# Block products of two batches merged into Strassen's seven, with the last heads moved earlier, in a fused attention and feed-forward kernel

**Profiler page.** The page is one execution under the profiler, slowest core; times in us unless marked ns, Lnnn a source line. Parts: engine busy times, 40 slices in busy tenths (PEclk is TensorE's granted clock), DMA queues, the critical chain, the costliest instruction groups (busy, mean ns, idle before and its releaser), DMA issues.

```text
span 1206.3 us, 16839 instructions
## 1 busy us (share of the span) xinstructions
PE 1195.9 (99%) x5907; PEld 1087.4 (90%) x5907; DVE 653.5 (54%) x1222; ACT 561.3 (47%) x1053; POOL 595.7 (49%) x542
## 2 busy tenths in 40 slices
PE   7999999999999999999999999999999999999998
PEld 6779999999999999999999999999999999999998
DVE  8951158888663477876652267877662111105610
ACT  8941145667541467666550257666662011105610
POOL 7969968879852356664326315764524100002221
PEclk8999999999999999999999999999999999999999
DMA  4569996687547677788668668887768665666663
GB/s 157 164 237 324 320 310 236 229 257 242 212 159 251 213 243 248 236 262 276 244 220 270 235 225 250 260 248 235 255 229 260 200 220 210 215 222 217 241 233 109
DMA packets 136787, 282.64 MB, mean 234 GB/s; under 512 B 50816, under 2 KB 59776, under 8 KB 136704
## 3 DMA queue, kind: packets, MB, share of 16 engines
q1 hardware_dynamic: 133104, 276.06, 68.7%
q10 hardware_dynamic: 3600, 5.51, 1.2%
HBM read 219.45 MB, written 46.40 MB: 220 GB/s over the span
## 4 chain that ended last, share of the span: by engine, by line
PE 95%; ACT 2%; DVE 2%; issue 1%; DMA 0%; SPq 0%; ACTq 0%
PE acc L913 27%; PE acc L914 27%; PE acc L912 27%; PE s_ps L809 3%; PE s_ps L810 3%; PE acc L864 2%; PE t_ps L884 2%; PE t_ps L886 1%; PE t_ps L846 1%; PE t_ps L830 1%; ACT prob L1103 1%; PE acc L902 1%; PE acc L904 1%; ACT prob L1096 0%; ACT h_lo_whole L1118 0%
## 5 line engine op out<-in xcount | busy, mean ns | idle before, releaser
L616 POOL TENSOR_SCALAR w_hi<-w_hi_whole 128x768 fp32r<-128x768 f32 (+1 forms) x84 | 77.6, 927 | 348.9 <-DMA w_hi_whole<-w 348.2
L912 PE MATMUL acc<-h_hi,w_hi 128*128 128x448 f32 x672 | 247.1, 368 | 0.0
L913 PE MATMUL acc<-h_lo,w_hi 128*128 128x448 f32 x672 | 245.7, 366 | 0.0
L914 PE MATMUL acc<-h_hi,w_lo 128*128 128x448 f32 x672 | 245.5, 365 | 0.0
L912 PE MATMUL acc<-x_hi,w_hi 128*128 128x448 f32 x576 | 211.0, 366 | 0.0
L913 PE MATMUL acc<-x_lo,w_hi 128*128 128x448 f32 x576 | 210.6, 366 | 0.0
L914 PE MATMUL acc<-x_hi,w_lo 128*128 128x448 f32 x576 | 210.6, 366 | 0.0
L914 PE MATMUL acc<-z_hi,w_lo 128*128 128x448 f32 x384 | 140.2, 365 | 0.0
L912 PE MATMUL acc<-z_hi,w_hi 128*128 128x448 f32 x384 | 140.2, 365 | 0.0
L913 PE MATMUL acc<-z_lo,w_hi 128*128 128x448 f32 x384 | 140.2, 365 | 0.0
L619 POOL TENSOR_TENSOR pt_lo<-pt_lo_whole,pt_hi 128x1344 fp32r<-128x1344 f32 x24 | 74.5, 3104 | 124.9 <-ACT pt_hi L1147 124.9
(11 more groups left out here) (150 smaller groups left out, 2129.4 us busy)
## 6 DMA issues: line engine op xcount, KB each, us to landing
w_lo<-w_pair SPq DMA_DIRECT2D x156, 384.0 KB, 3.9
w_hi<-w_pair SPq DMA_DIRECT2D x108, 384.0 KB, 3.7
w_lo_whole<-w SPq DMA_DIRECT2D x52, 384.0 KB, 4.0
w_pair<-w_lo SPq DMA_DIRECT2D x52, 384.0 KB, 4.4
qk_in_whole<-qk SPq DMA_DIRECT2D x37, 512.0 KB, 5.9
w_hi_whole<-w SPq DMA_DIRECT2D x48, 384.0 KB, 3.1
w_lo<-w_pair SPq DMA_DIRECT2D x36, 512.0 KB, 4.7
w_hi_whole<-w SPq DMA_DIRECT2D x36, 512.0 KB, 3.7
```

What stands on the lines that cost most here:

```text
L616: return e.tensor_scalar(out, in_, 1.0, 1.0, ALU.mult, ALU.mult)
L912: e.matmul(out[:, 0:S], w_hi[u % HI][:, wb, :], a_hi[:, kb, :], start=first, stop=False)
L913: e.matmul(out[:, 0:S], w_hi[u % HI][:, wb, :], a_lo[:, kb, :], start=False, stop=False)
L914: return e.matmul(out[:, 0:S], w_lo[u % LO][:, wb, :], a_hi[:, kb, :], start=False, stop=last)
```

**Old kernel.**

| what | value |
|---|---|
| median of 3 runs | 1207.94 us (1207.41 to 1209.23) |
| span of the profiled execution, and its time | 1206.3 us, first to last instruction on the core |
| TensorE busy | 1195.9 us (99%), 5907 matmuls |
| VectorE busy | 653.5 us (54%) |
| GpSimd busy | 595.7 us (49%) |
| ScalarE busy | 561.3 us (47%) |
| mean granted clock of TensorE | 0.997 of full |

**Task.**

```python
scores = cap * tanh((q @ k.T) / sqrt(64) / cap)
attn = softmax(scores)
x = attn @ v                            # heads side by side: (1792, 768)
h = sigmoid(x @ w_gate) * (x @ w_val)   # product 1: 768 -> 2 * 1536
z = h @ w_out                           # product 2: 1536 -> 768
h2 = z @ w_in                           # product 3: 768 -> 2048
y = (h2 * cos(h2)) @ w2_out             # product 4: 2048 -> 768
```

**Patch.** Products 3 and 4 of batches 2 and 3 no longer run at the end of each batch. Products 1 and 2 of both run first, and the two batches' results stand side by side as a matrix of 2 by 2 blocks (halves of the features by the two batches). Product 3 is then done by the Winograd form of Strassen's method: instead of eight block products there are seven, on sums and differences of the blocks of weights and of activations, and the result is put together by additions. Product 4 is treated in the same way, with the sums of its weights formed on GpSimd during batch 3 and stored to DRAM. In the joint product 3, GpSimd forms and splits the weights' sums, ScalarE rounds the rest, and VectorE does five additions for each unit beside the cosine's work; the unit's groups of TensorE are interleaved with those of the next. The heads of batch 3, which had two of three half units of products 1, 2 and 4 of batch 2, now have 31 of the 36 half units of products 1 and 2.

The diff, cut to its core:

```diff
+LAST_STEP_HALVES = {1: [n for n in range(4, 2 * U1) if n != 13], 2: list(range(2 * U2))}
...
+PLAIN = B - 2
+START = (0, UNITS, PLAIN * UNITS, PLAIN * UNITS + U1 + U2)
+TAIL = START[B - 1] + U1 + U2
+ZK, GK = KD // 2, KF2 // 2
+QUADS = U4 // 2
+SET = {5: 0, 6: ZK, 3: 2 * ZK, 7: 3 * ZK}
+ORDER4 = (1, 5, 2, 6, 3, 7, 4)
+BLOCK_OF = {1: (0, 0), 2: (0, 1), 4: (1, 1)}
+SUM_OF = {6: 0, 3: 1, 7: 2, 5: 3}
+GROUPS4 = len(ORDER4) * QUADS
+FORMS_OUT = ("11", "12", "22", "21")
+FORMS = ("11", "12", "22", "21")
...
-            for first in STEP_HALVES:
+            n, halves_of = -MOVED_AHEAD, STEP_HALVES if b < PLAIN else LAST_STEP_HALVES
+            for first in halves_of:
                 if first < stage:
-                    n += len(STEP_HALVES[first])
-            at = STEP_HALVES.get(stage, ())
+                    n += len(halves_of[first])
+            at = halves_of.get(stage, ())
...
+    third_order = [(0, 1), (0, 5)]
+    for unit in range(U3):
+        third_order += [(unit, 2), (unit, 3), (unit, 6), (unit + 1, 1), (unit, 7), (unit + 1, 5), (unit, 4)]
+    third_order = [(unit, i) for unit, i in third_order if unit < U3]
...
+    def banks3(j):
+        return (acc[2], acc[3], s_ps[:, 0, :]) if j % 2 == 0 else (s_ps[:, 1, :], acc[0], acc[1])
...
+            def sum_quad(j):
+                quad, out = quad_whole_of(j), s_whole[j % 2]
+                a11, a12, a21, a22 = [quad[:, n * ZK:(n + 1) * ZK, :] for n in range(4)]
+                s1, s2, s4, s3 = [out[:, n * ZK:(n + 1) * ZK, :] for n in range(4)]
+                if j == 0:
+                    all_heads_done(e)
+                elif j == 1:
+                    e.wait_ge(s_blockst, 64 * QUADS)
+                else:
+                    e.wait_ge(s_third, third_done(j - 2, 7))
+                e.wait_ge(*quad_loaded(j))
+                e.tensor_tensor(s1, a21, a22, ALU.add).then_inc(s_sum, 1)
+                e.tensor_tensor(s3, a11, a21, ALU.subtract).then_inc(s_sum, 1)
+                e.wait_ge(s_sum, 4 * j + 1)
+                e.tensor_tensor(s2, s1, a11, ALU.subtract).then_inc(s_sum, 1)
+                e.wait_ge(s_sum, 4 * j + 3)
+                e.tensor_tensor(s4, a12, s2, ALU.subtract).then_inc(s_sum, 1)
+                e.wait_ge(s_sum, 4 * j + 4)
+                for half in range(2):
+                    at = slice(2 * ZK * half, 2 * ZK * (half + 1))
+                    rounded(s_hi[j % 2][:, at, :], out[:, at, :]).then_inc(s_sumhi, 1)
+                    e.wait_ge(s_sumhi, 2 * j + half + 1)
+                    rest(s_lo[j % 2][:, at, :], out[:, at, :], s_hi[j % 2][:, at, :]).then_inc(s_sums, 1)
...
+            def split3(out, hi, lo, a_hi, a_lo, first, last, goes_on):
+                e.matmul(out[:, 0:S], hi, a_hi, start=first, stop=False, skip_group_check=goes_on)
+                e.matmul(out[:, 0:S], hi, a_lo, start=False, stop=False, skip_group_check=goes_on)
+                return e.matmul(out[:, 0:S], lo, a_hi, start=False, stop=last, skip_group_check=goes_on)
+            def third_group(j, i):
+                a, b, c = banks3(j)
+                out = {1: a, 2: a, 5: c, 3: c, 6: b, 7: b, 4: b}[i]
+                if i == 1:
+                    e.wait_ge(*quad_low_loaded(j))
+                    e.wait_ge(s_arnd, j + 1)
+                    if j >= 2:
+                        e.wait_ge(s_trig, PLAIN * KF2 + form_no(j - 2, "11") + 1)
+                if i == 5:
+                    e.wait_ge(s_sums, 2 * j + 1)
+                    if j == 1:
+                        e.wait_ge(s_zhi, B * KD)
+                    elif j >= 2:
+                        e.wait_ge(s_trig, PLAIN * KF2 + form_no(j - 2, "12") + 1)
+                if i == 2:
+                    e.wait_ge(s_c1, j + 1)
+                if i == 3:
+                    e.wait_ge(s_sums, 2 * j + 2)
+                    e.wait_ge(s_c5, j + 1)
+                if i == 6 and j >= 2:
+                    e.wait_ge(s_trig, PLAIN * KF2 + form_no(j - 2, "21") + 1)
+                if i == 7:
+                    e.wait_ge(s_u2, j + 1)
+                if i == 4:
+                    e.wait_ge(s_c22, j + 1)
+                for k in range(ZK):
+                    if j == 0:
+                        e.wait_ge(s_zop, z_op_no(i, k))
+                    if i in SET:
+                        hi, lo = s_hi[j % 2][:, SET[i] + k, :], s_lo[j % 2][:, SET[i] + k, :]
+                    else:
+                        at = {1: 0, 2: ZK, 4: 3 * ZK}[i] + k
+                        hi, lo = quad_of(j)[:, at, :], quad_low(j)[:, at, :]
+                    m = split3(out, hi, lo, z_hi_of(i, k), z_lo_of(i, k),
+                               i in (1, 5, 6) and k == 0, k == ZK - 1, i in (2, 3, 7, 4))
+                m.then_inc(s_third, 1)
+            def fourth_group(m):
+                n, q = divmod(m, QUADS)
+                i = ORDER4[n]
+                a, c = banks3(0)[q], banks3(1)[q]
+                out = c if i in (5, 3) else a
+                if is_sum(m):
+                    e.wait_ge(s_low4, len([x for x in range(m + 1) if is_sum(x)]))
+                else:
+                    e.wait_ge(s_rnd4, m + 1)
+                    e.wait_ge(s_lo4ld[m % 6], 16 * (m // 6 + 1))
+                if i == 1:
+                    e.wait_ge(s_trig, PLAIN * KF2 + form_no(U3 - 2, "21") + 1)
+                if i == 5:
+                    e.wait_ge(s_trig, PLAIN * KF2 + form_no(U3 - 1, "21") + 1)
+                if i == 2:
+                    e.wait_ge(s_d1, q + 1)
+                if i == 3:
+                    e.wait_ge(s_d5, q + 1)
+                if i == 6:
+                    e.wait_ge(s_ypair, q + 1)
+                if i == 7:
+                    e.wait_ge(s_v2, q + 1)
+                if i == 4:
+                    e.wait_ge(s_ypair, 2 * QUADS + q + 1)
+                for k in range(GK):
+                    if q == 0:
+                        e.wait_ge(s_gop, GK * n + k + 1)
+                    done = split3(out, hi4(m)[:, k, :], lo4(m)[:, k, :], g_hi_of(i, k), g_lo_of(i, k),
+                                  i in (1, 5, 6) and k == 0, k == GK - 1, i in (2, 3, 7, 4))
+                done.then_inc(s_fourth, 1)
...
+                if b < PLAIN:
+                    third_product(b)
+                    long_product(b, 4)
+            for j, i in third_order:
+                third_group(j, i)
+            for m in range(GROUPS4):
+                fourth_group(m)
...
+            def z_sums(j):
+                k = j % ZK
+                b11, b12, b21, b22 = [z_whole[p % 2][:, ZK * (p // 2) + k, :] for p in range(4)]
+                e.wait_ge(s_zhi, KD * (B - 1) + j + 1)
+                if j < ZK:
+                    e.tensor_tensor(z_whole_of(5, k), b12, b11, ALU.subtract).then_inc(s_zadd, 1)
+                    z_operand_low(5, k)
+                    return
+                n = ZK + 3 * k
+                e.wait_ge(s_zadd, n)
+                e.tensor_tensor(b12, b22, b12, ALU.subtract).then_inc(s_zadd, 1)
+                z_operand_low(3, k)
+                e.wait_ge(s_zadd, n + 1)
+                e.tensor_tensor(b11, b12, b11, ALU.add).then_inc(s_zadd, 1)
+                e.wait_ge(s_zadd, n + 2)
+                e.tensor_tensor(b21, b21, b11, ALU.subtract).then_inc(s_zadd, 1)
+                e.wait_ge(s_zadd, n + 3)
+                for i in (6, 7, 4):
+                    z_operand_low(i, k)
...
+            def pair_sum(out, j, i, of, other, done):
+                e.wait_ge(s_third, third_done(j, i))
+                e.tensor_tensor(out, of[:, 0:S], other, ALU.add).then_inc(done, 1)
+            def fifth(j):
+                if j == 0:
+                    e.wait_ge(s_blockst, 64 * QUADS)
+                e.wait_ge(s_c1, j + 1)
+                pair_sum(temps[:, 2 + j % 2, :], j, 5, banks3(j)[2], temps[:, j % 2, :], s_c5)
+            def sixth(j):
+                pair_sum(temps[:, 4, :], j, 6, banks3(j)[1], temps[:, j % 2, :], s_u2)
+            def h12(j):
+                c = banks3(j)[2][:, 0:S]
+                e.wait_ge(s_u2, j + 1)
+                pair_sum(c, j, 3, banks3(j)[2], temps[:, 4, :], s_c12)
+            def h22(j):
+                pair_sum(temps[:, 5, :], j, 7, banks3(j)[1], temps[:, 2 + j % 2, :], s_c22)
+            def h21(j):
+                pair_sum(banks3(j)[1][:, 0:S], j, 4, banks3(j)[1], temps[:, j % 2, :], s_c21)
+            def pair_form(j, form):
+                a, b, c = banks3(j)
+                return temps[:, 5, :] if form == "22" else {"11": a, "12": c, "21": b}[form][:, 0:S]
+            def angles(j, form):
+                n = form_no(j, form)
+                e.wait_ge(s_k, PLAIN * KF2 + n + 1)
+                if n < 2:
+                    e.wait_ge(s_out[n], 16 * PLAIN * U4 // 2)
+                angle = t_ps[n % 2][:, 0:S]
+                e.scalar_tensor_tensor(angle, tmp_i[n % 2], -TWO_PI_HI, pair_form(j, form), ALU.mult, ALU.add).then_inc(s_r1, 1)
+                e.wait_ge(s_r1, PLAIN * KF2 + n + 1)
```

(196 more changed lines are left out.)

372 lines of the change are left out of this document (332 added, 40 removed).

**After the run.** New time over old: 1.0506, so slower.

The kernel became slower: 1268.31 us (median of 5 runs, 1266.39 to 1275.53) against 1207.94 us, a ratio of 1.0506 with a 95% interval of 1.0478 to 1.0533. The profiled execution took 1275.53 us, with a span of 1273.4 us; it is the longest of the five, 7.2 us above the median, and its span is 67.1 us above the span before.

A forecast was written before the change was run, and what follows sets the result against it. The prediction took TensorE to bound the kernel to its end (95% of the chain of waits). Removed matmuls gave 29 us, less 10 us of losses, so 19 us: 1189 us forecast, range 1180 to 1202 us.

The forecast's parts named there:

- The gain: Products 3 and 4 of two batches: 144 matmuls fewer at 0.201 us each, 29 us, all on the path.
- The joint product 3: VectorE's 10.6 us of work per 12.7 us unit, in one order answering TensorE and ScalarE: 4 us lost over eight units.
- full clock throughout: Where the change acts, TensorE is busy without a gap at full clock, one matmul moving it on by 0.201 us.
- The heads' squeeze: Product 1 of batch 2: VectorE needs 18.6 to 21.7 us per pair against 20.5 us; 5 us of stalls.
- the DMA engines' share: Moves of blocks by DMA beside the heads: share 0.83 already, named among what could make the heads fall behind.
- The transitions between parts: At the seams of the joint product 3's term: 1 us lost.
- The other side: Heads' chain falls behind: 4 us more per pair, 1.5 us per joint unit, 36 us, about 1215 us; slower: 0.06.

**Why the prediction was wrong.**

It forecast 1189 us and a faster kernel; the kernel took 1268.31 us. The main cause: the joint product 3 and the heads beside products 1 and 2 of batch 2 no longer keep TensorE fed. In the joint product 3 the weights come late because of the fixed order of ScalarE's work, and beside the heads the moves of blocks come late because SyncE's queue has too many DMAs to issue. Those two parts lose 79 of 96 us, against 31 us that the change had to give from batch 2 on. With the rounding of the weights moved earlier, a third of the moves issued from another queue, and two late roundings of product 4's weights moved as well, the kernel took 1219.17 us: 49 of the 60 us by which it had become slower came back.

**The gain was sized rightly.** The prediction took 144 matmuls at 0.201 us, 29 us. Its rate counted matmuls that had begun before the stretch; the rate is 0.203 us, which gives 29 us as well. The profile after has 5763 matmuls in place of 5907, and where nothing stalls they follow each other at 0.203 to 0.207 us.

**The joint product 3 was mis-sized: 4 us forecast, 46 us measured.** The prediction added up VectorE's work in a unit (10.6 us of 12.7) and took a small loss from a nearly full engine. ScalarE's order did not stand in its sum. That order stalled TensorE six times of seven: ScalarE rounded the next unit's weights only behind two cosines, and those wait for VectorE, which waits for sums from TensorE. ScalarE was busy for 70 of 148.5 us, so no sum of busy times shows it. With that rounding alone moved ahead of the cosines, into a gap in which ScalarE was idle, the joint product 3 took 118.7 us in place of 148.5 and the kernel 1240.77 us. A unit then took 13.6 us, with VectorE busy for 11.6 of them in place of the 10.6 forecast, and the waits put down to VectorE sum to 5.5 us, close to the 4 us that the prediction had set down for it.

**The clock was left out, and made the stalls dearer.** The prediction had full clock throughout. After each of the seven stalls the granted clock was at its lower level, 1.2 GHz, for some microseconds; over the joint product 3 it averaged 0.87, and a matmul moved TensorE on by 0.37 us at the lower level, in place of 0.20. The seven stalls themselves are 24.5 us of the 46 us lost, and the lower clock is most of the rest: by their starts in the trace, some 83 matmuls of the part stand 0.37 us apart, which costs 14 us. The Trainium skill, page "TensorE: Matmul & The Clock Gate", Part 1, says that the throttled clock is the default and that activity releases it; the granted clock of this trace, 0.50 of full right after a stall and 1.00 some microseconds of work later, agrees.

**The heads' squeeze was mis-sized, with a cause left out: 5 us forecast, 32 us measured.** The prediction set VectorE's work, 18.6 to 21.7 us for a pair of heads, against the 20.5 us in which TensorE would do a pair and the products beside it. That work came out as forecast, at 20.4 us. Left out was the queue on which SyncE issues the DMAs: 24 moves of blocks for each pair at about 0.63 us, with the loads of weights and heads between them, took 22 us of the queue, more than TensorE's 20.5, and a pair came every 26.1 us. With four of twelve moves per head issued from ScalarE's queue a pair came every 23.7 us, the stretch fell from 200.2 to 181.9 us and the kernel to 1254.19 us, though VectorE and ScalarE did the same work. The trace before showed that queue already: its issues took 24 us for each pair, which did no harm while a pair came every 28.3 us. The prediction looked at the DMA engines' share, not at the queue that issues. Whether the queue's rate held the heads up, or the longer way of each pair through it, is open, since the queue also waited for VectorE for 2.6 us a pair.

**The transitions between parts were mis-sized: 1 us forecast, 17.2 us measured** (12.1 in the joint product 4, 5.1 in batch 3). In the joint product 4 TensorE waited 7.2 us for a low part that GpSimd began only after a late rounding on ScalarE, and for which it then needed 10.47 us beside VectorE in place of some 2.4. With two such roundings moved earlier, on top of the two other edits, the part fell from 114.2 to 110.0 us. In the run in which only the rounding of product 3 was moved, it took 112.4 us, so that 2 to 4 us come from this edit. In batch 3 the trace shows 3.5 us of waits for weight loads.

**The other side was named too small.** The prediction's adverse case, a squeezed chain of heads and slow joint units, came to 1215 us with 4 us per pair and 1.5 us per unit. It had the two right places; a pair lost 5.4 us and a unit 5.8 us.

With the three edits together the kernel was still at 1.0095 of the time before: of the 96 us, 43 remain against the 31 to be gained. The rest wasn't isolated: about 15 us beside the heads, 6 in batch 3, 14 in the joint product 3, where waits for VectorE and one stall at its start show, and 8 in the joint product 4.

**What to carry to other kernels.**

When a change takes work from the engine that bounds the kernel, lay one unit of the new part out in time over all queues, in their program order: an engine that is half idle can stall the others by doing the one needed thing last. Count the DMA issues of a queue as work of that queue, by number and not by bytes, before a stage is made denser. A stall of a few microseconds on TensorE costs more than its length where the granted clock falls with it: here seven stalls of 24.5 us cost some 14 us more in slow matmuls.

**What the runs showed of the hardware.**

- A move of one small block of the attention (42 or 56 KB) held SyncE's issuing queue for 0.6 to 0.8 us (eight in 5.09 to 6.18 us), while a weight load of 384 KB held it for 0.32 to 0.59 us as a rule: in these rows the queue's time does not go by bytes.
- VectorE's multiplication with both operands in SBUF took 1976 ns on average in the joint product 3, and 621 ns with one operand in PSUM (the line `h_lo_whole<-temps,scratch` against `h_hi_whole<-acc,scratch`):

```profile
L2253 DVE TENSOR_TENSOR h_lo_whole<-temps,scratch 128x448 f32<-128x448 f32 x7 | 13.8, 1976 | 4.8 <-ACT scratch L1752 4.8
...
L2253 DVE TENSOR_TENSOR h_hi_whole<-acc,scratch 128x448 f32<-128x448 f32 x11 | 6.8, 621 | 1.0 <-ACT scratch L1752 0.2
```

- It was slow beside GpSimd only. Six of its eight executions began during a subtraction of GpSimd and took 2.19 to 2.21 us (the first two rows); the last two, with GpSimd idle, took 0.62 us (the third row).

```profile
1032.32 1.85 POOL L872 TENSOR_TENSOR s_lo<-s_lo_whole,s_hi 128x768 fp32r<-128x768 f32 x1
1032.45 2.20 DVE L2253 TENSOR_TENSOR h_lo_whole<-temps,scratch 128x448 f32<-128x448 f32 x1 [0.81 <-ACT scratch L1752]
...
1160.08 0.62 DVE L2253 TENSOR_TENSOR h_lo_whole<-temps,scratch 128x448 f32<-128x448 f32 x1 [0.81 <-ACT scratch L1752]
```

- GpSimd in turn took 2.41 us for one low part of the joint product 4 and 5.7 us on average for two others (11.33 us), while VectorE added and split operands from SBUF. The Trainium skill, page "SBUF — State Buffer", section "Who interferes with whom", says that a VectorE instruction with two SBUF inputs contends with a GpSimd instruction that reads SBUF; these rows agree. What the contention costs the whole kernel wasn't tried.
